# Experts sorted by tile count, and their second weights split inside the tile loop

### What is the reference?

```
attention, B=8, H=8, S=576, d=64:
  q_s = softmax(q, over d);  k_s = softmax(k, over S)
  kv  = k_s^T @ v;           x = q_s @ kv          -> x [N=4608, D=512]
slot MoE (phi [512,32], E=8 experts of 4 slots, w1 [8,512,1024], w2 [8,1024,512]):
  logits = x @ phi
  slot_input = softmax(logits, over tokens)^T @ x
  slot_out[e] = relu(slot_input[e] @ w1[e]) @ w2[e]
  x = softmax(logits, over slots) @ slot_out
routed MoE (w_gate, w_output_gate [512,8], w1 [8,512,1024], w2 [8,1024,512]):
  e = argmax(x @ w_gate);  g = softmax(x @ w_gate)[e] * sigmoid(x @ w_output_gate)[e]
  out[token] = g * relu(x[token] @ w1[e]) @ w2[e]
```

### Which lines change?

Experts are ranked by their number of tiles, most first (`set_places`, `order`), and tiles follow in that order. `tile_r` holds the rank of a place and `tile_e` its expert; g is still kept by expert, v2 now by rank. Only rank 0's v2 is split ahead of the loop. Ranks 1 to 7 are loaded by `load_raw` from an address read from `order`, and their search, scaling and split are put between the tiles at fixed places (`MAX_AT`). `ready` waits for as many ranks as a place could need in the worst distribution of tiles; by the formulas of the diff the ranks 1 to 7 are first needed at places 5, 10, 15, 20, 25, 31 and 37, and `MAX_AT` is 1, 4, 9, 14, 19, 25 and 31. The loops are unrolled. Two further things come with it: the slot weights and v1 have other buffers and another order of loads, and two of the four products of the one-hot tables (`hot_tiles`) and the counting of places are moved or rearranged.

```diff
+        def raw_of(r):
+
+            return big[:, (r + 1) * WORDS:(r + 2) * WORDS]
+
+        raw_loaded = [[sem(f"raw_loaded{r}{u}") for u in (0, 1)] for r in (0, 1)]
+
+        def latest(p):
+
+            g, i = divmod(p, 6)
+            at_ = [(5 * g + i + min(g, more), NT + more) for more in range(8) if i < 5 or more > g]
+            return min(max(E * t // n for t, n in at_), E - 1)
+
+        def needed(p):
+
+            return max(latest(q) for q in range(p + 1))
+
+        FIRST_USE = [min(p for p in range(TILES) if needed(p) >= r) for r in range(E)]
+        MAX_AT = [None] + [max(FIRST_USE[r] - 6, 1) for r in range(1, E)]
 
...
+            def load_raw(r):
+                ev = sp.value_load(order[0:1, r:r + 1], min_val=0, max_val=E - 1)
+                for u in (0, 1):
+                    src = v2[ds(ev, 1)].rearrange("o (u c p) n -> p (o u) c n", p=P, u=2)[:, u]
+                    sp.dma_start(raw_of(r)[:, u * HALF:(u + 1) * HALF].rearrange("p (c n) -> p c n", n=M), src).then_inc(
+                        raw_loaded[r % 2][u], 16)
 
             load_k(0)
...
+            sp.wait_ge(slot_h_done, 4)
+            load_v1(0)
+            sp.wait_ge(slot_o_done, 4)
+            load_v1(1)
+            sp.wait_ge(slot_o_done, 5)
+            load_v1(2)
             sp.wait_ge(slot_h_done, 6)
-            load_v2(4)
-            sp.wait_ge(slot_o_done, 4)
-            load_w1(6)
-            sp.wait_ge(w_split, 2)
-            load_w2(5)
-            sp.wait_ge(w_split, 4)
-            load_w1(7)
-            sp.wait_ge(slot_o_done, 5)
-            load_v2(5)
-            sp.wait_ge(w_split, 6)
-            load_w2(6)
+            load_v1(3)
             sp.wait_ge(slot_o_done, 6)
-            load_w2(7)
-            sp.wait_ge(slot_h_done, 8)
-            load_v2(6)
+            load_v1(4)
+            sp.wait_ge(slot_o_done, 7)
+            load_v1(5)
+            sp.wait_ge(g_parts_done, 1)
+            sp.wait_ge(order_done, 1)
+            load_raw(0)
             sp.wait_ge(slot_o_done, 8)
-            load_v2(7)
-            sp.wait_ge(w_split, 10)
-            load_v1(0, 0)
-            load_v1(0, 1)
-            sp.wait_ge(w_split, 12)
-            load_v1(1, 0)
-            load_v1(1, 1)
-            for e in range(2, E):
-                for u in (0, 1):
-                    sp.wait_ge(g_parts_done, 2 * e - 3 + u)
-                    load_v1(e, u)
+            load_v1(6)
+            sp.wait_ge(g_parts_done, 2)
+            load_v1(7)
+            sp.wait_ge(g_parts_done, E)
+            load_raw(1)
+            sp.wait_ge(g_done, E)
+            for r in range(2, E):
+                sp.wait_ge(wtop_done, 2 * r - 2)
+                load_raw(r)
...
-            def w_low(k):
-
-                e, raw = SECOND[k], held("v2", k)[0]
-                for u in (0, 1):
-                    pool.wait_ge(w_hi_done, 2 * k + u + 1)
-                    pool.wait_ge(w_raw_scaled, 2 * k + u + 1)
-                    hi, lo = [w_pair[:, e, m, 4 * u:4 * u + 4].rearrange("p j n -> p (j n)") for m in (0, 1)]
-                    pool.tensor_tensor(lo, raw[:, u * HALF:(u + 1) * HALF], hi, ALU.subtract).then_inc(w_split, 1)
+            def w_low(r, u):
+
+                pool.wait_ge(w_hi_done, 2 * r + u + 1)
+                pool.wait_ge(w_raw_scaled, 2 * r + u + 1)
+                hi, lo = [w_pair[:, r, m, 4 * u:4 * u + 4].rearrange("p j n -> p (j n)") for m in (0, 1)]
+                pool.tensor_tensor(lo, raw_of(r)[:, u * HALF:(u + 1) * HALF], hi, ALU.subtract).then_inc(w_split, 1)
...
+            for p in range(3):
+                gather(p)
+            w_low(0, 0)
+            w_low(0, 1)
+            for p in range(3, 8):
                 gather(p)
             for p in range(TILES):
-                store(p, p % 2)
+                store(p)
                 if p + 8 < TILES:
                     gather(p + 8)
+                for r in range(1, E):
+                    if p == MAX_AT[r] + 2:
+                        w_low(r, 0)
+                    if p == MAX_AT[r] + 3:
+                        w_low(r, 1)
 
...
+            def w_hi(r, u):
+                act.wait_ge(w_scaled, r + 1)
+                if u == 0 and r:
+                    act.wait_ge(w_split, 2 * r)
+                act.activation(w_pair[:, r, 0, 4 * u:4 * u + 4].rearrange("p j n -> p (j n)"),
+                               raw_of(r)[:, u * HALF:(u + 1) * HALF], ACT.Copy, scale=scale_w[:, r:r + 1]).then_inc(w_hi_done, 1)
+
+            def w_raw(r, u):
+                half = raw_of(r)[:, u * HALF:(u + 1) * HALF]
+                act.wait_ge(w_hi_done, 2 * r + u + 1)
+                act.activation(half, half, ACT.Copy, scale=scale_w[:, r:r + 1]).then_inc(w_raw_scaled, 1)
...
-                relu(p, p % 2, p % 3, True)
+            for p in range(TILES):
+                relu(p, p % 2, p % 3, p >= 3)
+                for r in range(1, E):
+                    if p == MAX_AT[r] + 4:
+                        w_hi(r, 0)
+                        w_raw(r, 0)
+                    if p == MAX_AT[r] + 5:
+                        w_hi(r, 1)
+                        w_raw(r, 1)
 
...
+            def w_max(r, u):
+                dve.wait_ge(raw_loaded[r % 2][u], 16 * (r // 2) + 16)
+                if r:
+                    dve.wait_ge(wtop_spread, r)
+                dve.tensor_reduce(out=top[:, u:u + 1], in_=raw_of(r)[:, u * HALF:(u + 1) * HALF], axis=X, op=ALU.max,
                                   apply_absolute_value=True).then_inc(wtop_done, 1)
 
...
+
                 dve.wait_ge(past_step, 3)
-                dve.tensor_tensor_scan(tend[:, :], ones[:, 0:E], tiles_up, 0.0, ALU.mult, ALU.add).then_inc(past_step, 1)
+                dve.scalar_tensor_tensor(key[:, :], tiles_up[:, :], float(E), rank8[:, :], ALU.mult, ALU.add).then_inc(sort_step, 1)
+                dve.wait_ge(sort_step, 1)
+                dve.tensor_tensor(pairs[:, :, :], by_column(key[:, :]), by_row(key[:, :]), ALU.is_gt).then_inc(sort_step, 1)
+                dve.wait_ge(sort_step, 2)
+                dve.tensor_reduce(out=rank_of[:, :], in_=pairs[:, :, :], axis=X, op=ALU.add).then_inc(sort_step, 1)
+                dve.tensor_tensor(ahead[:, :, :], pairs[:, :, :], by_column(tiles_up[:, :]), ALU.mult).then_inc(sort_step, 1)
+                dve.wait_ge(sort_step, 3)
+                dve.tensor_tensor(turn_of[:, :, :], by_column(rank_of[:, :]), by_row(steps_f[:, 0:E]), ALU.is_equal).then_inc(
+                    sort_step, 1)
+                dve.wait_ge(sort_step, 4)
+                dve.tensor_reduce(out=tbase[:, :], in_=ahead[:, :, :], axis=X, op=ALU.add).then_inc(past_step, 1)
+                dve.wait_ge(sort_step, 5)
+                dve.tensor_tensor(pairs[:, :, :], turn_of[:, :, :], by_column(steps_f[:, 0:E]), ALU.mult).then_inc(sort_step, 1)
                 dve.wait_ge(past_step, 4)
-                dve.tensor_tensor(tbase[:, :], tend[:, :], tiles_up, ALU.subtract).then_inc(past_step, 1)
-                dve.wait_ge(past_step, 5)
...
-                finish(p, tile_at(p), p % 2, p // 2 if p >= 2 else None)
-
-            for p in range(6):
-                step(p)
...
+                    take(p + 6)
+                for r in range(1, E):
+                    if p == MAX_AT[r]:
+                        w_max(r, 0)
+                    if p == MAX_AT[r] + 1:
+                        w_max(r, 1)
+                    if p == MAX_AT[r] + 2:
+                        w_scale(r)
+                        unscale_of(r)
+                finish(p)
...
+            def turn_at(p):
+                return pe.value_load(tile_r[0:1, p:p + 1], min_val=0, max_val=E - 1)
...
+            def second(p, rv, part=range(FC)):
+                n, m = p % 2, p % 3
                 for j in part:
                     for h, w in ((h_hi, 0), (h_hi, 1), (h_lo, 0)):
                         last = pe.matmul(psum[4 + n], h[m][:, j * P:(j + 1) * P],
-                                         w_pair[:, ds(ev, 1), w, j, :].rearrange("p o n -> p (o n)"),
+                                         w_pair[:, ds(rv, 1), w, j, :].rearrange("p o n -> p (o n)"),
...
+            def ready(p):
+
+                if p + 3 < TILES:
                     pe.wait_ge(cs_copied, p + 3)
                 pe.wait_ge(h_hi_ready, 2 * p + 2)
                 pe.wait_ge(h_lo_ready, 2 * p + 2)
+                pe.wait_ge(w_split, 2 * needed(p) + 2)
+
+            def spread_at(p):
+                for r in range(1, E):
+                    if p == MAX_AT[r] + 2:
+                        spread_w(r)
+
```

More of the change, by code:

```diff
@@ L104, in vision_block_kernel @@
         slot_out = split_ct[:, 0:P].rearrange("p (c s) -> p c s", c=DC)
-        ring_a, ring_b = ring[:, 0, :], ring[:, 1, :]
+        pairs, ahead = [split_ct[:, a:a + E * E].rearrange("p (a b) -> p a b", a=E) for a in (P, P + E * E)]
+        place_a, place_g, place_u = [work[:, a:a + 48].rearrange("p (g i) -> p g i", g=8) for a in (1152, 1200, 1248)]
```

(163 more changed lines are left out.)

661 lines of the change are left out of this document (256 added, 405 removed).

### What did one profiled run look like?

How to read it: one execution, slowest core, us unless ns; L and a number is a source line. 1 busy time by engine, 2 the same in 40 slices (tenths; PEclk the granted TensorE clock), 3 DMA queues, 4 the chain that set the end, 5 groups by cost and what they waited for, 6 DMA issues and landing times.

```text
span 537.6 us, 12335 instructions
## 1 busy us (share of the span) xinstructions
PE 434.4 (81%) x4516; PEld 256.2 (48%) x4517; DVE 298.1 (55%) x515; ACT 220.7 (41%) x328; POOL 228.3 (42%) x145
## 2 busy tenths in 40 slices
PE   0579998998787445557688499999999999999992
PEld 0457776777455324452223254545445454545441
DVE  5887989971265733179387653544435443545330
ACT  0465767764415879484623231222113122222210
POOL 2565656533010769965600324433534443444121
PEclk9997999998979769666899989999999999999998
DMA  9898798699699999999595001111111111111111
GB/s 296 327 373 314 271 390 289 223 393 384 206 367 387 378 398 336 384 355 356 194 355 213 6 5 62 43 43 40 62 42 43 56 48 43 42 44 59 40 41 39
DMA packets 45001, 106.78 MB, mean 199 GB/s; under 512 B 4704, under 2 KB 5792, under 8 KB 44960
## 3 DMA queue, kind: packets, MB, share of 16 engines
q1 hardware_dynamic: 38032, 95.43, 48.0%
q0 software_dynamic: 4816, 10.06, 5.7%
q10 hardware_dynamic: 2112, 0.71, 0.6%
HBM read 96.25 MB, written 11.88 MB: 201 GB/s over the span
## 4 chain that ended last, share of the span: by engine, by line
PE 61%; DMA 13%; DVE 9%; issue 5%; ACT 5%; POOL 4%; SPq 1%; POOLq 0%; ACTq 0%; DVEq 0%
PE banks L1834 35%; DMA big<-in_q 6%; PE banks L1439 4%; DMA big<-in_moe_w 4%; PE banks L1825 4%; PE banks L1473 3%; DMA ring<-in_moe_w 2%; POOL big L554 2%; ACT big L719 2%; PE banks L1692 2%; PE banks L1488 2%; PE banks L1516 2%; POOL big L522 2%; PE banks L1636 1%; DMA kvg<-in_moe_w 1%
## 5 line engine op out<-in xcount | busy, mean ns | idle before, releaser
L1834 PE MATMUL banks<-big,work 128*128 x864 | 193.5, 379 | 3.6 <-issue 2.4
L1834 PEld LDWEIGHTS banks<-big,work 128*128 128x128 f16 x864 | 83.0, 98 | 96.9 <-issue 5.6
L901 ACT ACTIVATE work<-banks 128x512 f16<-128x512 f32 x86 | 46.2, 597 | 167.5 <-PE banks L1825 130.3
L1365 DVE TENSOR_SCALAR ring<-banks,tok,unscale 128x512 f32<-128x512 f32 x43 | 34.8, 810 | 113.8 <-PE banks L1834 105.4
L582 POOL DMA_INDIRECT out<-ring,token_of x43 | 43.5, 1012 | 126.2 <-DVE ring L1347 74.2
L574 POOL DMA_INDIRECT tok<-token_rows,token_of x43 | 44.0, 1023 | 38.7 <-DVE token_of L1249 24.5
L1357 DVE SCALAR_TENSOR_TENSOR work<-banks,work 128x512 f16<-128x512 f32 x86 | 55.1, 683 | 1.1 <-ACT work L901 1.0
L522 POOL TENSOR_TENSOR big<-big 128x1152 f32<-128x1152 f32 x16 | 33.6, 2118 | 31.3 <-DVE big L962 31.3
L1439 PE MATMUL banks<-big 64*64 64x128 f32 x1152 | 38.7, 282 | 9.9 <-ACT big L605 6.0
L515 POOL TENSOR_TENSOR big<-big 128x2304 f32<-128x2304 f32 x8 | 32.4, 4052 | 27.1 <-DVE big L943 27.1
L1439 PEld LDWEIGHTS banks<-big 64*64 64x64 f32 x1152 | 34.1, 139 | 14.3 <-issue 7.1
(11 more groups left out here) (222 smaller groups left out, 647.3 us busy)
## 6 DMA issues: line engine op xcount, KB each, us to landing
ring<-in_moe_w SPq DMA_DIRECT2D x20, 1024.0 KB, 8.4
big<-in_moe_w SPq DMA_DIRECT2D x9, 2048.0 KB, 11.6
big<-in_moe_w SPq DMA_DIRECT2D x10, 1024.0 KB, 12.9
big<-in_k SPq DMA_DIRECT2D x8, 1152.0 KB, 5.8
big<-in_q SPq DMA_DIRECT2D x8, 1152.0 KB, 12.3
big<-in_v SPq DMA_DIRECT2D x8, 1152.0 KB, 9.3
ring<-in_moe_w SPq DMA_DIRECT2D x4, 2048.0 KB, 14.5
kvg<-in_moe_w SPq DMA_DIRECT2D x4, 1024.0 KB, 7.3
```

The lines of the kernel that those rows point to most:

```text
L901: act.activation(h_hi[m][:, b * 512:(b + 1) * 512], psum[2 * n + b], ACT.Relu).then_inc(h_hi_ready, 1)
L1365: dve.tensor_scalar(y_out[n], psum[4 + n], srt[:, ds(t, 1), NS], unscale[:, ds(ev, 1)], ALU.mult, ALU.mult).then_inc(y_scaled, 1)
L1834: last = pe.matmul(psum[4 + n], h[m][:, j * P:(j + 1) * P], w_pair[:, ds(ev, 1), w, j, :].rearrange("p o n -> p (o n)"), start=j == 0 and ...
```

### What were the times without the change?

| | |
|---|---|
| measured time, median of 3 | 536.26 us (536.14 to 538.24) |
| profiled execution | 537.6 us span |
| PE busy | 434.4 us (81%) |
| VectorE (DVE) busy | 298.1 us (55%) |
| ScalarE (ACT) busy | 220.7 us (41%) |
| GpSimd (POOL) busy | 228.3 us (42%) |
| read from HBM, written | 96.25 MB, 11.88 MB |
| PE share of the chain that ended last | 61% |

### What happened to the run time?

The kernel now needs 5.6% more time.

The kernel takes 569.32 us (median of 4, 564.49 to 569.97), against 536.3 us before: ratio 1.0562, 95% interval 1.0519 to 1.0606. It is slower by about 33 us; 513 us was forecast. The profiled execution spans 567.6 us, against 537.6 us, so 30.0 us are to be found in the two traces.

What follows compares the result with a forecast made beforehand. Transfers bound the kernel from 160 to 230 us, then a VectorE, ScalarE and TensorE chain, then TensorE in the tile loop. Sum: 536 - 34 + 8 (rank 1's wait) + 3 (sharing) = 513 us, 8 times in 10 between 501 and 527.

Steps and rivals of the forecast that it cites:

- The transfers: Ahead of the loop: seven of eight sets of second weights, 14.7 MB, leave the full DMA stretch, 39 us at 373 GB/s.
- The start of the loop: Loop to start earlier, only 34 us taken off: slot chain, projections, folds, sort and rank 0's split remain ahead.
- The work beside TensorE: In the tile loop: moved work fits beside TensorE, half a set per tile; 3 us added for sharing memory and DMA.
- Rank 1: In the loop: starts at place 1, needed at place 5; second half split one to two tiles late, about 8 us wait.
- Ranks 2 to 7: In the loop: they start six places ahead and should be in time, so no wait was added.
- The rival: In the loop: all seven ranks keep TensorE waiting as long as rank 1, 7 x 8 us, giving 558 us.

### Why was the prediction wrong?

- **The transfers (right in mechanism, near in size).** Forecast was that moving seven sets of weights, 14.7 MB, out of the full stretch would save 39 us, of which 34 us would be left at the start of the loop. The first fold of g does come 34.3 us sooner (219.0 us, against 253.3 us; in five other kernels with the same first part at 214.9 to 217.5 us), and DMA stays full at 385 and 407 GB/s until then. TensorE's last wait ahead of this fold, 5.5 us, is no longer for a transfer but for VectorE, which gives the tokens their places. (The transfer that lands at 281 us in the kernel before is the last of v1 and no gate weight; the sum doesn't hang on it.)
- **The start of the loop (step missed, +15.4 us).** That 34 us was taken to reach the loop: 39 us, less 5 us for the chain, the sort and rank 0's split together. From the first fold to the first second product it is 76.6 us, against 61.2 us. Once the transfers no longer set the end of this stretch, it is a chain over TensorE, ScalarE and VectorE, and rank 0's search, spread and scaling were put into it between two folds: the sixth and the seventh fold stand at 251.17 and 268.66 us, where the fourth, fifth and sixth are some 5 us apart. In the kernel without the work of ranks 1 to 7, cutting rank 0's search, scaling and split to a few columns as well shortened the part from the fifth fold on from 47.3 us to 37.9 us. The rest was not separated by a run. It too lies between the sixth and the eighth fold, which are 27.9 us apart, against 8.3 us before; the granted clock is lower there (0.69, against 1.00), and the four matmuls of the seventh fold took 3.78 us for the 1.98 us of the sixth. From the first fold to the sixth the kernel is 3.7 us faster than before, and behind the eighth fold it takes 16.5 us, against 17.0 us, so the first gathers, which land late behind the split (5.4 us, against 2.4 us before), did not add to it. In all the loop started 19 us sooner, not 34 us (25 us at best in the other kernels).
- **The work beside TensorE (the step that failed; the main cause).** Forecast was that the moved work fits beside TensorE and costs 8 us for rank 1 and 3 us for contention; the loop grew by 48.6 us. With all work of ranks 1 to 7 left out of the loop the kernel took 524.6 us instead of 569.3 us, and the loop 220.7 us instead of 261.7 us: 41.0 us of the 48.6 us are this work. In this data all 36 tiles are of rank 0, so no tile uses what this work makes; TensorE waits for it at fixed places, as it must for a worse distribution of tokens. I had compared busy time per tile with the time of a tile, and it does fit: GpSimd is busy for 135 of 262 us. What doesn't fit is the order. Each engine runs its queue in order, the queues wait for each other in a ring (copy, search, last operation of the tile, store, gather, split), and each link sits directly ahead of one that TensorE needs within a tile or two.
- **GpSimd's subtraction is over half of it.** Cut to 16 columns, with everything else kept, the kernel took 544.9 us and the loop 239.4 us, so it accounts for 22.3 us. The other 18.7 us, which loads, search, scaling and small matmuls share with rank 1's place in the queue, were not separated. The subtraction costs in two ways. It delays the next store and the next split. And it holds VectorE's float16 copy from SBUF to SBUF, which took 4.45 us where it takes 0.2 us, ending with GpSimd's operation; nine more of these copies ran into a subtraction and ended 0.06 to 0.07 us behind it. The mean of the copy in the loop was 554 ns, and 197 ns with the subtraction cut. By the Trainium skill (SBUF — State Buffer, "SBUF: two separate sides") VectorE and GpSimd share one port pair as an exclusive lock, held for the whole instruction, against VectorE's two-port modes. The trace agrees: VectorE's copy from PSUM (0.21 us at 420.15 us) and its operation with a PSUM and an SBUF input (1.29 us at 418.12 us) ran at their usual length inside a subtraction of GpSimd (416.41 to 420.49 us). The copy of 4.45 us began 0.30 us ahead of its subtraction, but inside a gather of GpSimd, and was held through both.
- **Rank 1 (right in mechanism, size off).** A wait of 8 us was forecast as it has four places of lead, not six; it was 11.0 us. With the subtraction cut 4.6 us remained, which is the order of the queue alone.
- **Ranks 2 to 7 (wrong in a detail).** They were to be in time. Ranks 2 and 3 were, ranks 4 to 7 made TensorE wait for 1.7 to 2.8 us each. I counted six places of lead as six tiles, but one place in six holds no tile in this data (864 large matmuls are 36 tiles of 43 places). Leaving out the waits for all of ranks 1 to 7 brought the loop to 241.0 us, so together they cost 20.7 us with what follows from them (this overlaps with the subtraction's 22.3 us). Starting ranks 3 to 7 two places sooner removed the four waits and brought no time (571.5 us): the copy was held longer (876 ns a time), which exposed TensorE's register reads (17.0 us, against 12.0 us), and the search made TensorE wait (5.7 us, against 1.8 us).
- **Terms that were not in the sum.** TensorE now reads five registers in the middle of one tile in six, not three, and the gap there is 1.8 us or so, against 0.4 us: 7.6 us in the loop of the kernel without the ranks' work. With three reads the sum of these gaps was 4.1 us, for 12.0 us, and the loop 5.4 us shorter. The 28 small matmuls that spread the tops were busy for 5.4 us, in part beside others. And behind a pause the clock is lower: after the 11 us without work the granted clock was 0.50, which is the lower of the two levels (1.2 GHz), and the 24 matmuls of the next tile took 7.64 us, where 5.18 us is usual. Over the loop it was 0.95, against 1.00.
- **The rival.** The slower side that was named, every rank keeping TensorE waiting as rank 1 does, gave 558 us and was nearer in time than the forecast, but not in mechanism: only rank 1 has a long wait (11.0 us), the other six together wait 8.1 us, and of the 41 us half stays when nothing waits for a split.

### What carries over to other kernels?

Moving work from a stage bound by transfers to one where the engines are half idle is worth what the queues allow, not what the busy shares allow: for each moved operation, look at what stands behind it in its own queue, who waits for that, and whether that wait ends within the slack of one tile. A wait at a fixed place is paid even where the data doesn't need it. Long GpSimd operations beside VectorE copies from SBUF to SBUF deserve suspicion first. And where a stage is relieved of its transfers, a serial chain can be left, and what is put between two of its links then adds to it: here 9.3 us for rank 0's search, the spread of its top and its scaling.

### What did the runs show of the hardware?

- A GpSimd operation of 4.08 us held a VectorE float16 copy from SBUF to SBUF for 4.45 us; ten such copies that ran into one ended 0.06 to 0.07 us behind it. Copies from PSUM (0.21 us) were not held.
- Register reads of TensorE's sequencer are not free. Five of them showed as a gap of 3.2 us where a late wait stood just ahead of them, and as 1.7 to 1.8 us where the sequencer had run ahead of the array; three showed as 0.4 us. An estimate from these: 0.64 us each (3.2 us by five), of which about 1.5 us in all hides behind the matmuls queued before (3.2 less 1.7).
- After a pause of 11 us the granted clock stayed at 0.50 for some 8 us that held work again, and was at 0.77 in the 5 us behind that (windows of 335 to 352 us).
